# Merging VectorE operations in a recurrent-attention stage, with sums moved between TensorE, VectorE and ScalarE

## What was changed

The magnitudes multiply both parts of a decay in one operation, into a buffer of their own (`unit`, with the sign turned). ScalarE (`turn`) writes a swapped copy of the rows 4 to 10 of a piece into the scan's tile; for these rows a product reads both through one window and the two sums of a row become one of 128x96. The first two pieces' magnitudes are made together. Decay steps lie in other places between the other VectorE operations. The state's sum is added by TensorE in PSUM, through the identity matrix, in batches 0 to 2 (`sums_state`). ScalarE copies x twice (whole and rounded), VectorE makes the low part for three tiles at a time, in units 17 to 23 and at the start of the dense stage, and the logits take 3 matmuls of whole x instead of 9 of parts. The sums of squares of units 19 to 23 are made by VectorE. The peak of the logits is taken between the first dense products.

```diff
+PLAIN = 4
...
-    T = mem.at("decay", [PT, 2, MID, 2, 2, NCH, PAIRS], F32, RING)
-    flat = T[:, :, :, :, :, :, :].rearrange("p r i t s c g -> p r i t (s c g)")
...
+    both = mem.at("minus_normalised_and_decay", [PT, 2 * (ahead + decays)], F32, RING - ahead * 4)
+    assert mem.after <= ARENA
+    unit = both[:, 0:ahead].rearrange("p (r i t l) -> p r i t l", r=2, i=STEPS, t=2)
+    T = both[:, ahead:ahead + decays].rearrange("p (r i t s c g) -> p r i t s c g", r=2, i=MID, t=2, s=2, c=NCH)
+    flat = both[:, ahead:ahead + decays].rearrange("p (r i t l) -> p r i t l", r=2, i=MID, t=2)
+
+    def window(p, k):
+        here = (p % 2 * STEPS + k) * ROW_SIZE
+        apart = ahead + (p // NCH % 2 * MID + span(p).start + k) * ROW_SIZE - here
+        return both[:, here:here + 2 * apart].rearrange("p (k x) -> p k x", k=2)[:, :, 0:ROW_SIZE].rearrange(
+            "p k (t l) -> p k t l", t=2)
...
+    late_sums = mem.at("late_square_sums", [PT, 2, PAIRS * MID], F32, RING + 2 * PIECE)
+    LATE = UNITS - NCH + 1
     kept = lambda u: u - u // NCH
     passes_on = lambda u: u % NCH < NCH - 1
+    sums_state = lambda u: u < UNITS - NCH - 1
+    added_before = lambda u: sum(1 for v in range(u) if v % NCH and passes_on(v) and not sums_state(v))
...
-                    a = flat[:, p // NCH % 2, span(p), n - 3, :]
-                    nc.vector.scalar_tensor_tensor(out=a, in0=a, scalar=-1.0, in1=m, op0=ALU.mult, op1=ALU.mult).then_inc(
-                        normal_ready, 1)
+                    nc.vector.tensor_tensor(minus, flat[:, p // NCH % 2, span(p), :, :],
+                                            m.unsqueeze(2).to_broadcast([PT, rows, 2, LANES]), ALU.mult).then_inc(normal_ready, 1)
...
             def product(p, k):
                 if p >= UNITS:
                     return
                 if k == 0:
-                    dve.wait_ge(normal_ready, 2 * p + 2)
+                    dve.wait_ge(normal_ready, p + 1)
                 r, j = p // NCH % 2, span(p).start + k
-                if 0 < j < span(p).stop:
-                    if j > 1:
+                if j == 0:
+                    nc.vector.tensor_scalar(flat[:, r, 0, :, :], unit[:, p % 2, 0, :, :], -1.0, None, ALU.mult).then_inc(first_row, 1)
+                elif j < span(p).stop:
+                    if j == 1:
+                        dve.wait_ge(first_row, p // NCH + 1)
+                    else:
                         dve.wait_ge(scan_steps, scans(p, j))
-                    last, here = flat[:, r, j - 1, :, :], flat[:, r, j, :, :]
-                    nc.vector.tensor_tensor(prod[:, :, :, :], last.unsqueeze(1).to_broadcast([PT, 2, 2, LANES]),
-                                            here.unsqueeze(2).to_broadcast([PT, 2, 2, LANES]),
-                                            ALU.mult).then_inc(scan_steps, 1)
+                    last = flat[:, r, j - 1, :, :]
+                    if k < PLAIN:
+                        first = last.unsqueeze(1).to_broadcast([PT, 2, 2, LANES])
+                        second = unit[:, p % 2, k, :, :].unsqueeze(2).to_broadcast([PT, 2, 2, LANES])
+                    else:
+                        dve.wait_ge(turned, p + 1)
+                        first = last.unsqueeze(2).to_broadcast([PT, 2, 2, LANES])
+                        second = window(p, k)
+                    nc.vector.tensor_tensor(prod[:, :, :, :], first, second, ALU.mult).then_inc(scan_steps, 1)
 
             def sums(p, k):
                 if p >= UNITS:
@@ -280,8 +300,12 @@
                 if 0 < j < span(p).stop:
                     dve.wait_ge(scan_steps, scans(p, j) + 1)
                     here = flat[:, r, j, :, :]
-                    nc.vector.tensor_tensor(here[:, RE, :], prod[:, 0, RE, :], prod[:, 1, IM, :], ALU.subtract)
-                    last = nc.vector.tensor_tensor(here[:, IM, :], prod[:, 0, IM, :], prod[:, 1, RE, :], ALU.add)
+                    if k < PLAIN:
+                        nc.vector.tensor_tensor(here[:, RE, :], prod[:, 1, IM, :], prod[:, 0, RE, :], ALU.subtract)
+                        last = nc.vector.scalar_tensor_tensor(out=here[:, IM, :], in0=prod[:, 0, IM, :], scalar=-1.0,
+                                                              in1=prod[:, 1, RE, :], op0=ALU.mult, op1=ALU.subtract)
+                    else:
+                        last = nc.vector.tensor_tensor(here, prod[:, 1, :, :], prod[:, 0, :, :], ALU.subtract)
...
+            def late_sum(u):
+                if LATE <= u < UNITS:
+                    dve.wait_ge(sq_ready, u + 1)
+                    nc.vector.tensor_tensor(late_sums[:, :, :], sq[:, :, RE, :], sq[:, :, IM, :], ALU.add).then_inc(late_summed, 1)
+
+            def split_x(n):
+                dve.wait_ge(x_placed, SUB * (n + 1))
+                tiles = slice(n * SUB, (n + 1) * SUB)
+                nc.vector.tensor_tensor(mem.x[:, tiles, 1, :, :], mem.x_raw[:, tiles, 1, :, :],
+                                        mem.x[:, tiles, 0, :, :].bitcast(F32), ALU.subtract)
...
             def add_state(u):
-                if passes_on(u):
+                if passes_on(u) and u % NCH and not sums_state(u):
                     dve.wait_ge(kv_done, kept(u) + 1)
-                    if u % NCH:
-                        dve.wait_ge(state_ready, kept(u))
-                        nc.vector.tensor_tensor(ssum[:, :, :, :], state[:, u % 2, :, :, :], kv, ALU.add).then_inc(
-                            state_read, 1)
+                    nc.vector.tensor_tensor(ssum[:, :, :, :], state[:, u % 2, :, :, :], kv, ALU.add).then_inc(
+                        state_read, 1)
 
             def decay_state(u, t):
                 if passes_on(u):
                     b, c = divmod(u, NCH)
                     source = kv
-                    if c:
+                    if c and not sums_state(u):
                         source = ssum[:, :, :, :]
-                        dve.wait_ge(state_read, kept(u) + 1)
+                        dve.wait_ge(state_read, added_before(u) + 1)
+                    elif t == RE:
+                        dve.wait_ge(kv_done, kept(u) + 1)
                     across = W[:, b % 2, t, c * PAIRS:(c + 1) * PAIRS].unsqueeze(1).unsqueeze(3).to_broadcast([PT, 2, PAIRS, D])
                     dst = (st1, st2)[t]
                     nc.vector.tensor_tensor(dst[:, :, :, :], source, across, ALU.mult).then_inc(state_steps, 1)
-                    if t == IM and not c:
-                        dve.wait_ge(state_steps, 2 * kept(u) + 2)
-                        dve.sem_inc(state_read, 1)
-
-            def new_state(u):
+
+            def new_state(u, part):
                 if passes_on(u):
                     nxt = 1 - u % 2
-                    dve.wait_ge(state_steps, 2 * kept(u) + 2)
-                    nc.vector.tensor_tensor(state[:, nxt, RE, :, :], st1[:, RE, :, :], st2[:, IM, :, :], ALU.subtract)
-                    nc.vector.tensor_tensor(state[:, nxt, IM, :, :], st1[:, IM, :, :], st2[:, RE, :, :],
-                                            ALU.add).then_inc(state_ready, 1)
-
-            def x_low(u):
-                dve.wait_ge(xhi_placed, u + 1)
-                nc.vector.tensor_tensor(lo_of(u), xt, hi_of(u).bitcast(F32), ALU.subtract).then_inc(xlo_placed, 1)
...
-            for n in range(5):
+            for n in range(4):
             for p in range(NCH):
                 product(p, 0)
                 sums(p, 0)
                 product(p, 1)
+                add_squares_of_a(p + 2)
                 sums(p, 1)
                 product(p, 2)
                 normalise(p + 1, 0)
@@ -405,101 +438,118 @@
                 normalise(p + 1, 3)
                 sums(p, 5)
                 product(p, 6)
-                normalise(p + 1, 4)
                 sums(p, 6)
                 product(p, 7)
-                if p + 2 < NCH + 2:
-                    add_squares_of_a(p + 2)
                 for k in range(7, STEPS):
                     sums(p, k)
                     product(p, k + 1) if k + 1 < STEPS else None
             between_chunks(0)
             p = NCH
-            for k in range(3):
+            for k in range(8):
                 product(p, k)
                 sums(p, k)
             invert(0, 0)
+            product(p, 8)
             invert(0, 1)
+            sums(p, 8)
             divide(0)
+            product(p, 9)
+            normalise(p + 1, 0)
+            sums(p, 9)
             scale(0, LEFT)
+            normalise(p + 1, 1)
             scale(0, RIGHT)
-            for k in range(3, STEPS):
-                product(p, k)
-                if k < 8:
-                    normalise(p + 1, k - 3)
-                sums(p, k)
+            product(p, 10)
+            normalise(p + 1, 2)
+            sums(p, 10)
+            normalise(p + 1, 3)
 
             for u in range(UNITS):
                 a, p = u + 1, u + NCH + 1
                 product(p, 0)
+                mask(u, 0)
                 sums(p, 0)
+                mask(u, 1)
```

(189 more changed lines are left out.)

19 lines of the change are left out of this document (6 added, 13 removed).

## The computation

```python
def _attn_ref(q, k, v, a_re, a_im):
    mag = np.sqrt(a_re * a_re + a_im * a_im)
    scale = np.minimum(mag, 0.999) / (mag + 1e-06)
    a_re_n, a_im_n = (a_re * scale, a_im * scale)
    for t in range(S):
        ar, ai = (a_re_n[:, :, t, :, None], a_im_n[:, :, t, :, None])
        new_re = ar * S_re - ai * S_im
        new_im = ar * S_im + ai * S_re
        kv = np.einsum('bhd,bhe->bhde', k[:, :, t], v[:, :, t])
        S_re, S_im = (new_re + kv, new_im)
        y[:, :, t] = np.einsum('bhd,bhde->bhe', q[:, :, t], S_re)
    return y

def _moe_ref(x, w_gate, w1, w2):
    logits = x @ w_gate
    logits = logits - logits.max()
    P = np.exp(logits)
    for _ in range(8):
        P /= P.sum(1, keepdims=True) + 1e-09
        P /= P.sum(0, keepdims=True) + 1e-09
        P *= N / E
    for e in range(E):
        out += P[:, e:e + 1] * (np.maximum(x @ w1[e], 0.0) @ w2[e])
    return out
```

## The kernel as it stood

| what | value |
|---|---|
| median of 3 runs | 2481.51 us |
| the profiled execution | 2487.49 us, span 2485.6 us |
| busy: PE, PEld, DVE, ACT, POOL | 2272.2, 2179.3, 1121.8, 741.8, 188.2 us |
| attention stage in the trace | 0 to about 497 us; the dense products begin at 499.23 us |
| 105 to 400 us: L272 x182, L283 x182, L284 x182 | 64.3, 37.2, 36.9 us |
| 0 to 105 us: DVE newton L246 waits for ACT scale L502 | 9.6 us, 5 times, longest 4.8 us |

### One profiled run, no edit

How to read it: one execution, slowest core, us unless ns; L and a number is a source line. 1 busy time by engine, 2 the same in 40 slices (tenths; PEclk the granted TensorE clock), 3 DMA queues, 4 the chain that set the end, 5 groups by cost and what they waited for, 6 DMA issues and landing times. The chain is left out here.

```text
span 2485.6 us, 40527 instructions
## 1 busy us (share of the span) xinstructions
PE 2272.2 (91%) x13790; PEld 2179.3 (88%) x13791; DVE 1121.8 (45%) x2470; ACT 741.8 (30%) x1293; POOL 188.2 (8%) x176
## 2 busy tenths in 40 slices
PE   0387888999999999999999999999999999599998
PEld 0276667899999999999999999999999999488897
DVE  6899997644433333333333333333333332464422
ACT  5576675522111111211212211111121122254432
POOL 0000000011010110100101101001011000022221
PEclk9967777999999999999999999999999999699999
DMA  3021221110000000000000000000000011344210
GB/s 129 22 76 66 76 69 39 36 52 1 25 26 0 26 25 0 25 0 25 25 0 25 25 0 25 0 25 25 0 25 26 0 45 39 108 154 141 85 39 22
DMA packets 44715, 96.78 MB, mean 39 GB/s; under 512 B 4101, under 2 KB 26651, under 8 KB 44640
## 3 DMA queue, kind: packets, MB, share of 16 engines
q1 hardware_dynamic: 40672, 84.97, 10.1%
q0 software_dynamic: 3968, 10.82, 1.3%
HBM read 161.83 MB, written 10.81 MB: 69 GB/s over the span
## 5 line engine op out<-in xcount | busy, mean ns | idle before, releaser
L998 PE MATMUL bank<-x_parts,w_hi 128*128 (+1 forms) x3072 | 783.9, 336 | 0.1
L883 ACT ACTIVATE h_hi<-bank 128x384 fp32r<-128x384 f32 x512 | 250.2, 492 | 1250.8 <-PE bank L998 1250.7
L998 PEld LDWEIGHTS bank<-x_parts,w_hi 128*128 128x128 f32 x3072 | 554.9, 188 | 0.2 <-DVEq L920 0.2
L952 DVE SCALAR_TENSOR_TENSOR h_lo<-bank,h_hi 128x384 fp32r<-128x384 f32 x512 | 284.2, 557 | 577.6 <-ACT h_hi L883 577.6
L998 PE MATMUL bank<-x_parts,w_lo 128*128 (+1 forms) x1536 | 514.1, 335 | 0.0
L1010 PE MATMUL bank<-w_hi,h_hi 128*128 128x384 f32 x1536 | 513.3, 334 | 0.0
L1010 PE MATMUL bank<-w_hi,h_lo 128*128 128x384 f32 x1536 | 513.1, 334 | 0.0
L1010 PE MATMUL bank<-w_lo,h_hi 128*128 128x384 f32 x1536 | 513.0, 334 | 0.0
L972 DVE SCALAR_TENSOR_TENSOR mixed<-bank,gate,mixed 128x384 f32 (+1 forms) x336 | 207.6, 618 | 442.4 <-PE bank L1010 442.4
L998 PEld LDWEIGHTS bank<-x_parts,w_lo 128*128 128x128 f32 x1536 | 289.2, 188 | 0.0
L1010 PEld LDWEIGHTS bank<-w_hi,h_hi 128*128 128x128 f32 x1536 | 288.5, 188 | 0.0
(11 more groups left out here) (197 smaller groups left out, 1949.5 us busy)
## 6 DMA issues: line engine op xcount, KB each, us to landing
routed_w_raw<-in_moe_w SPq DMA_DIRECT2D x64, 1536.0 KB, 6.6
w_raw<-in_moe_w SPq DMA_DIRECT2D x32, 768.0 KB, 6.0
q_k<-in_qk SPq DMA_DIRECT2D x24, 512.0 KB, 3.6
decay<-in_a SPq DMA_DIRECT2D x20, 528.0 KB, 5.0
v_rows<-in_v SPq DMA_DIRECT2D x24, 192.0 KB, 2.3
mixed_rows<-mixed SPq DMA_DIRECT2D x4, 1152.0 KB, 4.6
decay<-in_a SPq DMA_DIRECT2D x4, 432.0 KB, 4.8
routed_x<-mixed_rows,gather_now POOLq DMA_INDIRECT x31, 3.3
```

The source lines that it names most:

```text
L883: nc.scalar.activation(h_parts[par][0][:, c, :], h_bank[c], ACT.Relu).then_inc(h_hi, 1)
L952: nc.vector.scalar_tensor_tensor(out=h_parts[par][1][:, c, :], in0=h_bank[c], scalar=0.0, in1=h_parts[par][0][:, c, :].bitcast(F32), op0=A ...
L998: last = nc.tensor.matmul(h_bank[c].rearrange("p (u s) -> p u s", u=SUB), w1_parts[half][w][:, k, c * PT:(c + 1) * PT], mem.x[:, bass.ds(b ...
```

## Measured

The kernel now needs 0.56% less time.

The changed kernel takes 2469.24 us (median of 6 runs), the kernel before 2481.46 us over the runs made beside it: a ratio of 0.9944, with a 95% interval of 0.993 to 0.9957. That is 12 us less, where 35 were forecast, and 4 us above the range that was given. The profiled execution took 2468.14 us.

A forecast was written before the change was run, and what follows sets the result against it. VectorE was taken to bound the scan units; 18 of 29 us there, 7 at the start, 7 in the last units and 2 to 3 from the peak made 35 us less: 2446 us, range 2424 to 2465.

The forecast's parts named there:

- The price of an operation by its start-to-start time: VectorE in scan units: overlapping operations save less than their durations; 0.08 us a merged row, about 0.47 for x's low part.
- spacing with merged magnitudes: VectorE in scan units: better spacing of operations and the merged magnitudes may give 0.2 us a unit.
- ScalarE's load: Scan units: two swapping copies and a second copy of x take about 2 us of ScalarE's 4.6 us wait a unit.
- TensorE's ring: Scan units: the chain from ScalarE's key rows through TensorE's sums and output, at low clock, about 16 to 17 us.
- The start: Before the units: the wait between the first two pieces goes, with merged rows about 7 us saved together.
- 4.8 us wait between the first two pieces: At the start: a wait of 4.84 us, claimed to go entirely.
- The forecast's own way to a loss: Scan units: ScalarE's late swap delays the scan's fifth row 2.5 us in each of 17, giving 2490 us; slower 0.03.
- The last seven units and the peak: Last units: less TensorE and state work saves about 1 us each, 7 us; peak between dense products saves 2 to 3.

## Afterwards

### Why the prediction was half right, and the sum wrong

The change makes the kernel 12 us faster, 2481.5 to 2469.2 us, because VectorE, which bounds units 0 to 16 (busy 272.9 of 282 us before, 253.0 of 263 after), has less to do in them: sixteen periods took 262.4 us instead of 281.5. Each part was put back alone. With two sums for every row of the scan these units took 6.4 us longer, with the state's sum on VectorE 7.2 us, with the low part of x made in each unit 6.6 us. Together that is 20.2 us, close to the 19.1 that were won. The same code for these units took 262.4 and 264.6 us in two traces, so each of the three is good to about 2 us.

Point by point:

- The price of an operation by its start-to-start time, not its duration, was right: 0.08 us for a merged row, 0.47 for a tile of x. For 17 units the prediction priced the merged sums at 10 us, the low part of x at 8, the state's sum at 7 and spacing with merged magnitudes at 3, some 29 us, and then took 18 of them, for ScalarE's load and TensorE's ring. 19.1 was measured over sixteen periods, and the parts at 6.4, 6.6 and 7.2 us. That 18 came so close is in part luck: the ring of 16 to 17 us was not worked out from rows, and the state's sum was priced too high by its count (12 sums of 0.46 us are 5.5 us). No run was made on the spacing.
- The start was forecast to save 7 us and saved 2.3. VectorE had its share: the first batch's scan ended 5 us earlier (85.2 instead of 90.1 us). Of the 4.8 us wait between the first two pieces, which was to go, 1.4 us stayed, and the first product came 1.6 us later (20.3 instead of 18.7 us). The step that failed is that an earlier end of the scan was taken for an earlier first unit. ScalarE's swapped copies of the first pieces, two of which stood 2.3 and 5.0 us for VectorE, push ScalarE's magnitudes back, so that the first unit's decays were placed 3 us after the scan, and VectorE then stood 3.8 us for another copy in unit 0. The forecast's own way to a loss was such a wait of 2.5 us in every unit; it came true in unit 0 only, and in units 1 to 16 such waits were 1.8 us in all. With the copies and merged sums kept out of pieces 0 to 7 the first output came 5.0 us earlier, the units kept their gain (263.8 us), and the kernel took 2460.6 us. With two sums for every row, at the start and in the units, it took 2466.4 us, no more than with the merged sums: what they won in the units the start had cost.
- The last seven units and the peak were forecast to save 7 and 2.5 us. In the traces they cost 2.7 (90.0 us instead of 87.3). The step that failed is that work taken from TensorE was counted as time, at an unchanged clock. TensorE's 512-wide sums of squares and six small matmuls a tile went, but from the output's copy of unit 17 to the dense products the changed kernel took 76.2 us at a granted clock of 0.81, where the kernel before took 74.6 and 75.0 us at 0.91 and 0.88. By the granted clock about 29 of the 76 us went at the lower of its two levels (1.2 instead of 2.4 GHz), against 13 and 18 us before; the last 12.5 us ran at it throughout. Two unread matmuls of 128x512 behind each of these units raised the clock to 0.98 and made this stretch 70.3 us long, 4 to 5 us shorter than before the change, and the kernel took 2462.6 us instead of 2469.2. So at the full clock some of the forecast saving is there.
- That the removal alone lowered the clock in the last units is not shown, for no run put this work back on TensorE: the last 12.5 us ran at 0.50 in one of the two traces before the change too, and VectorE's new low parts for three tiles of x (1.35 us each) also lie in these units, ahead of masks that TensorE waits for. The Trainium skill, in "TensorE: Matmul & The Clock Gate", section "HAM oscillation — how this bites in real kernels", tells of short bursts of matmuls between which the engine waits for a DMA, and is throttled again behind each wait. Here the waits are for other engines, and the traces agree as to the outcome: in the changed kernel the clock fell from 1.00 to 0.50 as TensorE had stood 2.5 us for VectorE's mask in unit 23, and the filler kept it at 1.00 there. The first period of the last units, from unit 16 to 17, moves with the clock by itself: 12.4 and 18.1 us in the two traces before, 13.8 us after.
- The time behind the dense stage was not in the sum at all. It was 364.1 and 364.2 us in two traces before, and 365.2 to 369.5 us in six traces of kernels with the change, whose instructions there are those of before; the changed kernel itself took 5.3 us more. Between 40 and 100 us behind the last dense product's start TensorE was busy 50.3 us instead of 54.3, so that is where most of it goes. No run was made on its cause, and it stays open. The kernel before gave the same time twice, but the six kernels with the change differ by 4.3 us among themselves with the same instructions there, so the 5.3 us cannot be put down to the change either.
- The dense stage took 1622 us in every trace, so taking the peak between its products did not lengthen it. The time from the last output's copy to the first dense product was 5.1 us, and 5.9 and 8.1 us in the two traces before: 0.8 or 3.0 us less, where 2 to 3 were forecast.

So the 35 us forecast become 13.5 in the spans of the traces: 18 against 19.1 in the units, 7 against 2.3 at the start, 9.5 against -2.7 in the last units, 0 against -5.3 behind the dense stage.

### What to carry to other kernels

Where one engine is over 95% busy, what leaves it is worth its start-to-start time, and each part can be priced and checked alone. But moving work to an engine that has slack on average is only free where it has slack at that point: look at the fill of the pipeline, where the helper's queue is in a chain, apart from the steady part, and use the cheap form there. And do not count matmuls taken from a TensorE that waits for others as time won: look at the granted clock of that stretch, before and after. Two traces of one kernel differed by 5.3 us in one stretch here, so cut the stretch at its periods before a small difference is explained.

### What the hardware showed

A VectorE product of 128x192 is followed after 0.39 us by a sum that reads it, but after 0.27 us by an operation that does not (24.21 to 24.48 us after the change), so an independent operation between two dependent ones hides 0.12 us:
```profile
24.21 0.36 DVE L294 TENSOR_TENSOR step_products<-nus_normalised_and_decay 128x192 f32<-128x192 f32 x1
24.48 0.70 DVE L262 SCALAR_TENSOR_TENSOR scale<-nus_normalised_and_decay,scale 128x528 f32<-128x528 f32 x1
...
29.05 0.36 DVE L294 TENSOR_TENSOR step_products<-nus_normalised_and_decay 128x192 f32<-128x192 f32 x1
29.44 0.26 DVE L308 TENSOR_TENSOR nus_normalised_and_decay<-step_products 128x96 f32<-128x96 f32 x1
```
Two back-to-back copies on ScalarE, of 0.48 and 0.47 us, start 0.39 us apart. The Trainium skill, in "ScalarE: Activation LUTs", section "What ACT_TABLE_LOAD costs", gives an overlap of about 93 ns for such operations; the trace agrees, with 0.48 - 0.39 = 0.09 us.
